# One Silu in place of Sigmoid and product, an earlier drain, a later split of w_in, and a buffer of its own for tile 3's x

**Trace summary.** How to read it: one execution, slowest core, us unless ns; L and a number is a source line. 1 busy time by engine, 2 the same in 40 slices (tenths; PEclk the granted TensorE clock), 3 DMA queues, 4 the chain that set the end, 5 groups by cost and what they waited for, 6 DMA issues and landing times. The chain is left out here.

```text
span 1397.8 us, 27959 instructions
## 1 busy us (share of the span) xinstructions
PE 1366.3 (98%) x9379; PEld 1230.3 (88%) x9380; DVE 1124.0 (80%) x1922; ACT 461.0 (33%) x681; POOL 662.9 (47%) x519
## 2 busy tenths in 40 slices
PE   8999999999999999999999999999989999999998
PEld 4666678778888888887999999999989999999998
DVE  4888559989999999885977777778797777777874
ACT  3887400240001021112444343444453333333331
POOL 2466707798612872407777667776531011101111
PEclk9999999999999999999999999999999999999999
DMA  9994765887733773545555455454773434333330
GB/s 352 372 352 152 250 182 121 235 259 188 209 87 105 218 219 91 127 100 183 141 137 126 131 135 135 114 142 121 237 244 126 136 120 147 123 123 132 130 133 38
DMA packets 296479, 233.28 MB, mean 167 GB/s; under 512 B 173656, under 2 KB 256984, under 8 KB 288864
## 3 DMA queue, kind: packets, MB, share of 16 engines
q1 hardware_dynamic: 261424, 154.88, 38.3%
q10 hardware_dynamic: 26736, 58.65, 12.8%
q0 software_dynamic: 8256, 18.96, 3.6%
HBM read 145.01 MB, written 87.42 MB: 166 GB/s over the span
## 5 line engine op out<-in xcount | busy, mean ns | idle before, releaser
L866 PE MATMUL ps<-wf,xf 128*128 128x256 f32 x3024 | 365.2, 284 | 4.5 <-DVE xf L2044 4.3
L866 PEld LDWEIGHTS ps<-wf,xf 128*128 128x128 f32 x3024 | 364.6, 193 | 5.1 <-ACT cb L1448 4.2
L866 PE MATMUL ps<-xf,wf 128*128 128x256 f32 x2646 | 319.3, 283 | 0.1
L866 PEld LDWEIGHTS ps<-xf,wf 128*128 128x128 f32 x2646 | 318.3, 192 | 0.3 <-ACT cb L1393 0.3
L866 PE MATMUL ps<-weights,hT 128*128 (+1 forms) x1032 | 241.5, 390 | 1.9 <-DVE hT L1925 1.5
L866 PEld LDWEIGHTS ps<-weights,hT 128*128 128x128 f32 x1032 | 193.5, 188 | 43.1 <-issue 2.9
L2354 POOL DMA_INDIRECT out<-o_sb,tok_u x36 | 39.3, 1093 | 315.7 <-DVE o_sb L2094 265.5
L2186 POOL TENSOR_TENSOR weights<-stage,weights 128x1024 fp32r<-128x1024 f32 x56 | 132.5, 2398 | 103.2 <-ACT weights L1281 103.2
L1281 ACT CAST weights<-stage 128x1024 fp32r<-128x1024 f32 x56 | 57.9, 1051 | 358.9 <-PE ps L866 184.1
L1867 DVE STREAM_TRANSPOSE ps<-ps 32x128 f32<-32x128 f32 x512 | 169.7, 331 | 6.6
L866 PE MATMUL ps<-weights,xT 128*128 (+1 forms) x624 | 151.8, 398 | 5.3 <-DVE xT L1811 2.2
(11 more groups left out here) (245 smaller groups left out, 1814.2 us busy)
## 6 DMA issues: line engine op xcount, KB each, us to landing
g_rows<-h SPq DMA_DIRECT2D x144, 256.0 KB, 2.7
raw<-g_rows SPq DMA_DIRECT2D x36, 1024.0 KB, 4.9
stage<-w ACTq DMA_DIRECT2D x53, 512.0 KB, 4.5
w_forms<-fm ACTq DMA_DIRECT2D x16, 896.0 KB, 5.2
y_rows<-y_sb SPq DMA_DIRECT2D x43, 256.0 KB
x_in<-x_rows SPq DMA_DIRECT2D x164, 64.0 KB
wf_f<-w_forms SPq DMA_DIRECT2D x11, 896.0 KB, 7.0
q_sb<-qT SPq DMA_DIRECT2D x8, 1152.0 KB, 9.3
```

Of the source, the lines that this page charges most:

```text
L866: mm = pe.matmul(o, left(a_), right(b_), start=first and n == 0, stop=last and n == 2)
```

**Timings so far.**

| what | value |
|---|---|
| median of 3 runs | 1401.17 us (1400.06 to 1404.16) |
| the profiled execution: own time, span | 1399.66 us, 1397.8 us |
| TensorE (PE) busy | 1366.3 us, 98% of the span |
| VectorE (DVE), GpSimd (POOL), ScalarE (ACT) busy | 1124.0, 662.9, 461.0 us |
| products of the gate on GpSimd, L2333 and L2339 | 72 of mean 1435 ns, 65 of mean 1681 ns |
| granted TensorE clock, mean | 0.995 of full speed |

**Reference program.**

```python
p_packed = sm_attn(p, k, v)                  # 8 x 8 heads, 576 tokens, 64 wide
x = sm_attn(q, p_packed, p_packed)           # -> 4608 tokens x 512
expert_idx = np.argmax(logits, axis=1)       # 8 experts
for e in range(E):
    h = np.maximum(x[mask] @ w1[e], 0.0)     # 512 -> 1024
    out[mask] = gate_w[mask, None] * (h @ w2[e])
h = out @ w_in                               # 512 -> 2048
g = h * (1.0 / (1.0 + np.exp(-h)))
return g @ w_out                             # 2048 -> 512
```

**Patch.** The gate becomes one Silu on ScalarE, in place; the two sigmoid buffers and the products on GpSimd and VectorE go. GpSimd's drain stands ahead of the scatter of the last pair but one, no longer of the last. GpSimd's split of the second block of `w_in` waits for `x_lo`, that is, until VectorE has split the x of the first group. Tile 3's x is loaded into a buffer of its own as soon as the sums of squares are done, the paddings of the four last experts and the store of tile 0's y follow it, and then come the loads of tiles 4 and 5.

```diff
-        sg01, sg23 = y.put("sg01", [P, 2 * HW], F32), y.put("sg23", [P, 2 * HW], F32)
+        x_third = f.put("x_third", [P, DM], F32)
...
                 src = in_blocks(x_rows_d[bass.ds(row, P), :])
+                to = x_in[par] if past(t, 4) else (x_in[0], x_third)[t - 2]
                 for b in range(4):
-                    sp.dma_start(as_blocks(x_in[par], b), src[:, b]).then_inc(x_in_done[par], 16)
+                    sp.dma_start(as_blocks(to, b), src[:, b]).then_inc(x_in_done[par], 16)
...
             load_x(2, 0)
-            for e in range(3, E):
+            pad(3)
+            sp.wait_ge(sq_done, TPB * B)
+            sp.wait_ge(pad_out, 32)
+            load_x(3, 1)
+            for e in range(4, E):
                 pad(e)
+            sp.wait_ge(place_done, 1)
+            store_y(0)
             sp.wait_ge(pad_out, 16 * (E - 2))
-            sp.wait_ge(sq_done, TPB * B)
+            load_x(4, 0)
             sp.wait_ge(up_done, 2)
-            load_x(3, 1)
-            sp.wait_ge(place_done, 1)
-            with sp.Fori(1, REAL // 2 - 1) as r:
+            load_x(5, 1)
+            store_y(1)
+            with sp.Fori(2, REAL // 2 - 1) as r:
...
-            def sig_23(m, i):
+            def silu_23(m, i):
                 act.wait_ge(c23_done, m + 1)
-                if past(m, 1):
-                    act.wait_ge(g23_done, m)
-                act.activation(sg23, h23[i % 2], ACT.Sigmoid).then_inc(sig23_done, 1)
+                act.activation(h23[i % 2], h23[i % 2], ACT.Silu).then_inc(g23_done, 1)
...
-            def gate_23(m):
-                pool.wait_ge(sig23_done, m + 1)
-                h = h23[m % 2]
-                pool.tensor_tensor(h, h, sg23, ALU.mult).then_inc(g23_done, 1)
...
             def scatter_out(n, par):
-                if n == NSB - 1:
+                if n == NSB - 2:
                     pool.drain()
...
             lo_w(0, 0)
             pool.wait_ge(gate_moved, 16 * 5)
+            pool.wait_ge(x_lo, 2)
             lo_w(0, 1)
```

More of the change, by code:

```diff
@@ L330, in attention_moe_mlp @@
         first_kept, u_step, c23_done, c01_done = sem("first_kept"), sem("u_step"), sem("c23_done"), sem("c01_done")
-        sig01_done, sig23_done, g01_done, g23_done = (
-            sem("sig01_done"), sem("sig23_done"), sem("g01_done"), sem("g23_done"))
+        g01_done, g23_done = sem("g01_done"), sem("g23_done")
         g01_out = [sem(f"g01_out{n}") for n in range(2)]
@@ L1393, in keep_p1, with silu_01 @@
                 act.copy(cb[:, 0, :], bank[6][:, 0:HW]).then_inc(first_kept, 1)
-            def sig_23(m, i):
+            def silu_23(m, i):
                 act.wait_ge(c23_done, m + 1)
-                if past(m, 1):
-                    act.wait_ge(g23_done, m)
-                act.activation(sg23, h23[i % 2], ACT.Sigmoid).then_inc(sig23_done, 1)
-            def sig_01(m, i):
+                act.activation(h23[i % 2], h23[i % 2], ACT.Silu).then_inc(g23_done, 1)
+            def silu_01(m, i):
                 act.wait_ge(c01_done, m + 1)
-                if past(m, 1):
-                    act.wait_ge(g01_done, m)
-                act.activation(sg01, h01[i % 2], ACT.Sigmoid).then_inc(sig01_done, 1)
+                act.activation(h01[i % 2], h01[i % 2], ACT.Silu).then_inc(g01_done, 1)
             def group(g, par, last=False):
@@ L1414, in group @@
                         keep_p1(m)
-                        sig_23(m - 1, (i - 1) % NPR)
+                        silu_23(m - 1, (i - 1) % NPR)
                     else:
                         if past(m, 1):
-                            sig_23(m - 1, (i - 1) % NPR)
+                            silu_23(m - 1, (i - 1) % NPR)
                         keep_p1(m)
                     if past(m, 1):
-                        sig_01(m - 1, (i - 1) % NPR)
+                        silu_01(m - 1, (i - 1) % NPR)
                     if not past(g, 1) and i == 1:
@@ L1467, in _ @@
                 hi_w(0, i)
-            act.activation(act_warm, act_warm, ACT.Sigmoid)
+            act.activation(act_warm, act_warm, ACT.Silu)
             for i in EARLY:
@@ L1480, in _ @@
             hi_w(1, 6)
-            sig_23(m_last, NPR - 1)
+            silu_23(m_last, NPR - 1)
             hi_w(1, 7)
-            sig_01(m_last, NPR - 1)
+            silu_01(m_last, NPR - 1)
             hi_g_plain(1, 0)
@@ L1800, in turn_x @@
                 dve.wait_ge(xT_lo, t)
-                dve.transpose(bank[2], x_in[par]).then_inc(xT_done, 1)
+                dve.transpose(bank[2], x_third if isinstance(t, int) and t == 3 else x_in[par]).then_inc(xT_done, 1)
             def split_x(t):
@@ L2003, in add_23 @@
                 dve.tensor_tensor(halves(h01[i % 2]), halves(bank[3 * (i % 2)]), cb[:, 0:2, :], ALU.add).then_inc(c01_done, 1)
-            def gate_23(m, i):
-                dve.wait_ge(sig23_done, m + 1)
-                dve.tensor_tensor(h23[i % 2], h23[i % 2], sg23, ALU.mult).then_inc(g23_done, 1)
             def lo_w(k):
@@ L2067, in group @@
                     add_6(m, i)
-                    if past(m, 1) and not past(g, 1):
-                        gate_23(m - 1, (i - 1) % NPR)
                     if not last and i in (0, 2):
@@ L2365, in _ @@
             scale(3, 0)
-            gate_01(0)
             lo_w(0, 6)
-            gate_01(1)
             scale(3, 1)
-            gate_01(2)
             lo_w(0, 7)
[L2372 to L2376, removed]
-            lo_w(1, 0)
[L2378 to L2386, removed]
+            for j in range(2):
+                scale(4, j)
+            lo_w(1, 0)
+            for u in range(5, 2 * NGRP):
+                for j in range(2):
+                    scale(u, j)
             pool.wait_ge(tok_done, 1)
```

**Predicted.** The prediction took TensorE, busy 98% of the span, to bound the kernel, so only its ended waits count: 1.3 + 2.5 + 1.7 = 5.5 us, giving 1395.7 us, range 1392.8 to 1399.2.

**Outcome.** New time over old: 0.9917, so faster.

The changed kernel takes 1390.01 us (median of 4 runs, 1389.43 to 1392.36), against 1402.0 us for the kernel before on the same chip (1400.06 to 1404.16): a ratio of 0.9917, with a 95% interval of 0.9898 to 0.9937, so 12 us faster by the medians. The profiled executions took 1399.66 us before and 1389.43 us after, 10.2 us apart; it is these that the two traces show.

What follows compares the result with a forecast made beforehand.

Steps and rivals of the forecast that it cites:

- the three places: End of the expert stage, change from gates to second matrix, and end of the kernel: 1.3, 2.5 and 1.7 us gained.
- the change from the gates to the second matrix: Second block of the second matrix: Silu shortens the chain and leaves VectorE alone; 2.5 us of TensorE's 4.04 us wait.
- a chain: Gates to second matrix: GpSimd's product delays a gate's store, VectorE stands 1.17 us for it, TensorE waits 4.04 us at the end.
- The sharing: Same place: beside one GpSimd product VectorE's L2024 took 1.78 us, without one 0.68; Silu leaves VectorE alone there.
- The split of `w_in` behind `x_lo`: End of expert stage: VectorE's four pieces of x fall from 7.56 to about 4.6 us, ending TensorE's 1.27 us wait; 1.3 us.
- The drain one pair sooner: End of kernel: the drain falls into a 17.5 us idle stretch, the last two scatters start sooner; 1.7 us.
- The loads of x: Expert stage: earlier load of tile 3's x and earlier store of y meet no visible TensorE wait; 0 us.
- The rival: Expert stage: paddings and y store delay loads or crowd expert weights, TensorE stands some 9 us, near 1405 us; slower: 0.04.

**Why the prediction was right in kind and too small in size.**

The forecast was 1395.7 us, 5.5 us faster than before, with a range from 1392.8 to 1399.2 us; measured were 1390.0 us, 12 us faster. The direction and the three places were right. The main cause of the outcome is the Silu, by what it takes off GpSimd beside the last group of gates: alone in the kernel before it made it 7.7 us faster, and when GpSimd was given 16 unread products beside the last group of the changed kernel, TensorE's wait at the start of the second matrix came back, 3.17 us in place of 0.20, with the fall of the clock.

- At the change from the gates to the second matrix the forecast took 2.5 us of TensorE's wait of 4.04. This is the step that failed. In the two traces the lead, by which the same instruction starts sooner after the change, grew there from 2.0 to 8.6 us: 3.84 us of that wait, two waits of 0.25 us shortly before it, about 1.5 us of matmuls at the lower clock behind it (0.69 in the stretch from 1048 us before, 1.00 after), and the rest in small steps.
- For this term the forecast gave two reasons: a chain in which VectorE waits 1.17 us for the store of a gate that had waited for GpSimd's product, and the sharing between VectorE and GpSimd. The sharing was right, but it was counted as one slow sum of VectorE, 1.78 in place of 0.68 us. The runs show that VectorE is late by a queue of such delays over the whole last group: the products that nobody waits for cost 1.8 us by the end of the group and 1.1 us behind it, and brought back 3.17 us of the wait. The chain is not needed for the wait: with the old gate and only the drain and the split of `w_in` changed, VectorE waited for no store at that place, and TensorE still waited 4.03 us; with the old gate and only the loads of x changed it was the same, with 4.69 us. Whether the 1.17 us cost anything in the trace that the forecast read stays open. What makes the difference between 3.17 us beside unread products and 4.03 to 4.69 us beside the real ones no run separates; with the drain and the split alone VectorE's three remainders behind the group took 7.50 us, beside unread products 6.99, without products 5.88.
- The forecast left out what an idle TensorE pays afterwards. The table of the kernel before showed a mean clock of 0.995, and its row of the wait has 28 matmuls in 5.03 us, 180 ns each, where the same row after has 50 in 6.23 us, 125 each. That row was the one on which the term rested.
- The split of `w_in` behind `x_lo` was to bring 1.3 us, perhaps a little more. Right: VectorE's four pieces took 4.09 us (forecast 4.6), the waits of 0.29 and 1.27 us at the next tile went, and the lead there is 2.0 us.
- The drain one pair sooner was to bring 1.7 us. Right: the lead grew by 1.6 us at the end. Drain and split by themselves made the kernel before 3.4 us faster (forecast 3.0).
- The loads of x were to bring nothing. Right. By themselves they gave a ratio of 1.0011 (0.9999 to 1.0023), and the changed kernel without them is as fast, 1388.63 us. In the traces TensorE reaches the tile at which it had waited 0.97 us for xT at 182.69 us, not at 184.58, and at 288 us the two are level: both wait there for the expert weights, 2.0 us in all before and 3.3 us after, and after also 1.2 us more for hT. That the clock fell there before (0.95 on average from 255 to 290 us) and not after (1.00) changed nothing for the same reason: TensorE then came sooner and waited longer.
- The rival, a jam in the expert stage that costs 9 us, did not come: TensorE's longest wait for expert weights after is 1.4 us.

The parts fit together. In the traces of before and after the lead grows by 2.0 us with the split of `w_in`, by 6.6 us at the second matrix and by 1.6 us at the end, 10.2 us in all; in the trace with the Silu alone it grows by 6.7 us at the second matrix. By the ratios Silu alone (7.7 us) and drain and split (3.4 us) make 11.1 us, against 11.6 us for the whole change and 12.2 us without the loads of x (ratio 0.9913, 0.9892 to 0.9934). Which of these is nearest is not settled by these runs: single runs of the kernel before lay between 1397.4 and 1404.2 us.

The Trainium skill, "SBUF — State Buffer", Who interferes with whom, says that a VectorE instruction with two inputs in SBUF contends with a GpSimd instruction that reads SBUF, that the ports which the two share are an exclusive lock, and that the order of issue decides who blocks. The trace of the kernel before agrees; of VectorE and GpSimd at 1010 us it has these lines (timeline):

```profile
1010.63 3.12 DVE L2013 TENSOR_TENSOR wf<-wf_f,wf 128x1792 fp32r<-128x1792 f32 x1
...
1011.83 3.08 POOL L2333 TENSOR_TENSOR h<-h,sg 128x512 f32<-128x512 f32 x1
...
1016.11 2.02 DVE L2013 TENSOR_TENSOR wf<-wf_f,wf 128x1792 fp32r<-128x1792 f32 x1
```

VectorE's remainder started while a GpSimd product ran (L2339, 1009.85 to 1011.87 us), lay 1.24 us beside it and took 1.1 us longer than the one at 1016.11, at whose start no product ran; the next product started while this remainder ran, lay 1.92 us beside it and took 3.08 us, where one without company takes 1.29.

**What to carry to other kernels.**

When work is taken off a helper engine, do not price it by its own chain alone: look at which busy engine it ran beside, add up that engine's delays over the whole stage, and find the wait where its queue is next needed. A long wait of TensorE costs more than its length where the granted clock falls behind it, so price it with the matmuls that follow at the lower clock, here 1.5 to 2.8 us for waits of 3.17 to 4.69 us. A wait that one trace shows upstream, here VectorE's 1.17 us for a store, is not yet the cause of the wait downstream: see whether another run with the same code has the one without the other. And loads made earlier are worth nothing where a later arrival, here the expert weights, sets the time for both.

**What the runs showed of the hardware that was not expected.**

- GpSimd's drain after scatters is long. In the kernel before GpSimd's last scatter before it ended at 1382.74 us, and the next started at 1393.18, 10.44 us later, although its data was ready at 1390.19; in the runs with Silu alone and with the loads of x alone, which keep the drain there, the gap is 10.44 us too. With the drain one pair sooner the gap is 7.72 us, and the drain passes unseen in an idle stretch of 17.51 us.
- Short waits do not bring the clock down every time. In the kernel before, waits of 0.29 and 1.27 us near 638 us left it at 1.00 between 630 and 650 us; in the run with the loads of x alone, waits of 0.59 and 1.27 us at the same place were followed by a fall, and it was 0.91 there on average. At each of the five waits of 3.17 us or more at the start of the second matrix, in as many profiled executions, it fell; in two of them over 1 us before the wait ended, and there the fall cost the most behind it: 2.8 us behind the wait of 3.17 us with products in all groups, against 1.7 us behind a wait of the same length with products in the last group alone.
